# Order of the experts by their number of slots, and three reordered waits, in an attention and mixture-of-experts kernel

## What was changed

VectorE takes the first maximum of the next pair's tile 3 ahead of its copy of unit 1. TensorE forms the scores of tile 3 after seven of the nine exponentials, and those of tiles 2 and 0 after all nine. The sort key of the experts takes in their number of slots: the star stays first, the others follow with the larger first, and this adds two steps to VectorE's table work. GpSimd waits for the end of a scatter one slot later.

```diff
-ONEHOT, ... TABLES = ..., 100
+ONEHOT, ... TABLES = ..., 102
...
             def rows_out(s, rows):
                 wait_reg(pool, y_done, s + 2)
                 pool.indirect_dma_start(out_d, ..., yrow, None, ...).then_inc(sc_done, 16)
+
+            def rows_free(s):
                 wait_reg(pool, sc_done, s * 16 + 16)
                 pool.sem_inc(y_free, 1)
...
             rows_out(0, ahead_rows(0))
+            rows_free(0)
...
             def one_slot(s):
                 gather(s + 2)
+                rows_free(s - 1)
+                pool.drain()
                 rows_out(s, idx[:, 1:2])
-                pool.drain()
...
                 inverses(i, 2)
+                if not last:
+                    maxes(i + 1, first_group[:1])
                 unit(i, 1, bank(1))
                 if not last:
-                    maxes(i + 1, first_group)
+                    maxes(i + 1, first_group[1:])
...
-                begin(V.tensor_tensor(before[:, 0], over_mid(end, E), over_last(end, E), ALU.is_lt))
+                begin(V.scalar_tensor_tensor(end, least, -float(E), end, ALU.mult, ALU.add))
...
                 step(V.tensor_copy(n_sl, tmp_i[:, 1, :]))
+                step(V.scalar_tensor_tensor(rel, n_sl, -float(2 * E), end, ALU.mult, ALU.add))
+                step(V.tensor_tensor(before[:, 0], over_mid(rel, E), over_last(rel, E), ALU.is_lt))
                 step(V.tensor_tensor(before[:, 1], before[:, 0], over_mid(n_sl, E), ALU.mult))
...
                     pe.wait_ge(qk_lo, i * 2 + 4)
+                    pe.wait_ge(exp_done, i * NR + (NR - 2))
+                    scores(i + 1, un, (3,))
                     pe.wait_ge(exp_done, i * NR + NR)
-                    scores(i + 1, un, (3, 2, 0))
+                    scores(i + 1, un, (2, 0))
```

More of the change, by code:

```diff
@@ L61 @@
 RECORDS = P + E * REGION
-ONEHOT, DEST, SHIFTED, GATED, STAR, LOGITS, TABLES = (5, 34, 55), (11, 40, 64), (14, 43, 58), (17, 47, 67), 22, (44, 49), 100
+ONEHOT, DEST, SHIFTED, GATED, STAR, LOGITS, TABLES = (5, 34, 55), (11, 40, 64), (14, 43, 58), (17, 47, 67), 22, (44, 49), 102
 SPLITS = WCH // 2
```

## The program it belongs to

```
scores = q @ k.T / 8, masked by blocks of 64;  attn = softmax(scores) @ v
x  = attn as [2304, 512]
h  = x @ w_in;  s = h * softmax(h);  x = (layernorm(s) * g) @ w_out
logits = unit(x) @ unit(expert_emb).T / tau;  e = argmax(logits)
out = gate * (relu(x @ w1[e]) @ w2[e])      # only the tokens of e
```

## The kernel as it stood

| | |
|---|---|
| median of 3 runs | 664.65 us (662.42 to 667.96) |
| profiled execution | 670.95 us, span 669.2 us |
| mean granted TensorE clock | 0.985 |
| TensorE busy | 637.2 us (95%) |
| VectorE, ScalarE, GpSimd busy | 443.6, 333.0, 227.0 us |
| weight pairs loaded for the experts | 40, so 5 experts have tokens |

### Its profile

One profiled execution on the slowest core, in us unless ns is written; L12 is line 12 of the kernel. 1 busy time (PEld: TensorE's weight loads), 2 busy tenths in 40 slices (PEclk: granted clock), 3 DMA queues, 4 the chain that ended last, 5 costly groups with the idle time before them and its releaser, 6 DMA issues.

```text
span 669.2 us, 14707 instructions
## 1 busy us (share of the span) xinstructions
PE 637.2 (95%) x4214; PEld 527.8 (79%) x4215; DVE 443.6 (66%) x995; ACT 333.0 (50%) x716; POOL 227.0 (34%) x305
## 2 busy tenths in 40 slices
PE   5999999999999999999999989789999989999995
PEld 4888888888888888878888777678888867887884
DVE  6899999988558998989999857352222277273221
ACT  4788888987454454444445652342221366263211
POOL 4677777765122122211253344111111111111111
PEclk9899999999999999999999989889999999999999
DMA  6233443431301010010122141544111178141101
GB/s 194 84 100 112 137 120 105 118 104 47 126 32 64 31 63 31 32 63 32 63 73 102 52 138 35 187 143 148 60 44 47 47 256 291 57 157 32 47 32 41
DMA packets 33576, 61.02 MB, mean 91 GB/s; under 512 B 9713, under 2 KB 10865, under 8 KB 33410
## 3 DMA queue, kind: packets, MB, share of 16 engines
q1 hardware_dynamic: 29458, 49.77, 23.5%
q0 software_dynamic: 3936, 10.51, 4.8%
q10 hardware_dynamic: 144, 0.29, 0.2%
HBM read 47.24 MB, written 13.84 MB: 91 GB/s over the span
## 4 chain that ended last, share of the span: by engine, by line
PE 70%; DVE 9%; ACT 7%; issue 7%; DMA 5%; POOL 1%; ACTq 0%; DVEq 0%; SPq 0%; POOLq 0%
PE H L1463 15%; PE OE L1622 13%; PE OUT L1519 13%; PE HE L1622 11%; PE ring L1423 4%; PE O L1437 4%; ACT prob L640 4%; PE S L1405 4%; DMA raw<-in_w 3%; PE HTP L1616 2%; PE TR L1539 2%; ACT wx L734 1%; DVE nmax L882 1%; PE XTP L1600 1%; DVE nmax L875 1%
## 5 line engine op out<-in xcount | busy, mean ns | idle before, releaser
L1622 PE MATMUL OE<-wx,t_hi 128*128 (+1 forms) x320 | 104.4, 408 | 4.2 <-DVE t_lo L1286 3.2
L522 POOL TENSOR_SCALAR prob<-prob,rinv 128x512 f32<-128x512 f32 (+2 forms) x144 | 91.0, 648 | 45.2 <-DVE rinv L890 45.2
L1622 PE MATMUL HE<-wx,x_hi 128*128 (+1 forms) x320 | 101.7, 399 | 0.1
L640 ACT ACTIVATE prob<-S,nmax 128x512 f32<-128x512 f32 (+2 forms) x144 | 77.7, 561 | 29.9 <-DVE nmax L875 28.6
L1519 PE MATMUL OUT<-wx,t_hi 128*128 128x512 f32 x288 | 90.7, 396 | 1.0 <-DVE t_lo L1012 1.0
L1022 DVE SCALAR_TENSOR_TENSOR dot<-x,emb_b 128x512 bf16<-128x512 f32 x120 | 90.6, 789 | 0.0
L1463 PE MATMUL H<-wx,x_hi 128*128 128x512 f32 x288 | 81.0, 403 | 0.6 <-ACT prob L640 0.3
L783 ACT ACTIVATE scr<-HE 128x512 f32<-128x512 f32 x40 | 23.8, 596 | 99.5 <-PE HE L1622 98.3
L1622 PEld LDWEIGHTS OE<-wx,t_hi 128*128 128x128 f32 x320 | 57.9, 191 | 16.3 <-issue 4.8
L1286 DVE TENSOR_TENSOR t_lo<-HTP,t_hi 128x512 fp32r<-128x512 f32 x40 | 27.6, 690 | 61.5 <-ACT t_hi L788 61.5
L1622 PEld LDWEIGHTS HE<-wx,x_hi 128*128 128x128 f32 x320 | 58.8, 189 | 11.9 <-DVE x_lo L1281 0.5
(11 more groups left out here) (206 smaller groups left out, 1229.5 us busy)
## 6 DMA issues: line engine op xcount, KB each, us to landing
raw<-in_w SPq DMA_DIRECT2D x40, 512.0 KB, 4.7
x_rows<-x SPq DMA_DIRECT2D x18, 256.0 KB, 2.3
k_raw<-in_kT SPq DMA_DIRECT2D x15, 288.0 KB, 3.1
vm<-in_v_main SPq DMA_DIRECT2D x16, 256.0 KB, 2.6
wraw<-in_w_moe SPq DMA_DIRECT2D x16, 256.0 KB, 3.4
x_rows_ahead<-x SPq DMA_DIRECT2D x14, 256.0 KB, 2.1
q_raw<-in_qT SPq DMA_DIRECT2D x16, 144.0 KB, 3.0
q_raw<-in_qT SPq DMA_DIRECT2D x16, 128.0 KB, 2.8
```

The lines of the kernel that those rows point to most:

```text
L522: nc.gpsimd.tensor_scalar(p, p, rinv[:, r:r + 1], 1.0, ALU.mult, ALU.mult).then_inc(norm_done, 1)
L640: nc.scalar.activation(to, scores_of(name), ACT.Exp, bias=nmax[:, r:r + 1], accum_out=psum_[:, r:r + 1]).then_inc(exp_done, 1)
L1622: mm = T.matmul(to, x[:, k, :], wx[:, bass.ds(par, 1), part, chunk, :].rearrange("p o n -> p (o n)"), start=(first and n == 0), stop=(last ...
```

## Forecast, written ahead of the run

It took TensorE to bound the kernel wherever the change acts, so reordering pays only where TensorE waits. From 664.65 us it took about 2.7 us, mainly for the slots, predicting 662.0 us, range 658.5 to 666.0.

## Measured

Run time went down by 0.74%.

The changed kernel takes 660.01 us in the median of 12 runs (658.63 to 663.09), against 664.46 us (662.42 to 667.96) before: a ratio of 0.9926, estimated over all runs, with a 95% interval of 0.9903 to 0.9948, or 3.5 to 6.4 us less (4.9 us by the ratio, 4.5 us between the medians).

A forecast was written before the change was run, and what follows sets the result against it.

The forecast's parts named there:

- 3.2 us in the slots: Expert slots: larger experts first puts the single slot last, so a 5.6 us loss becomes twice 1.2, gaining 3.2 us.
- 0.5 us in the attention: Attention: TensorE hardly waits there, so the reordering gains 0 to 1.5 us, 0.5 likely.
- Its condition for the 3.2 us: Expert slots: only one of the last experts has one slot; if two do, only about 1 us is gained.
- the price it gave to an expert of one slot with another behind it: Expert slots: 5.6 us lost around a single-slot expert, which hides the next split worse than several slots (1.2 us).
- the strongest way to the other side: Attention: unit 3 waits for the later copy, 0.3 us every pair, and slots gain only 1 us: about 668 us.
- TensorE's split wait: Attention, weight load for tile 3's scores: splitting the wait gives back at most 0.1 us for each of 15 pairs.
- The maximum: Attention, VectorE: put before the 0.66 us copy, it starts no earlier to speak of and moves the copy later.
- The scatter: GpSimd's later scatter wait: releases nothing that TensorE waits for, so no gain was counted.
- The extra table steps: VectorE's table work for the sort key: two added steps, about 0.4 us, fall into an idle gap.

## Looking back

### Why the prediction was right in its total and not in most of its terms

**The main cause.** The kernel became 4.5 us faster by its medians, 4.9 us by the ratio, chiefly because the larger experts now come first, so that no slot in which weights are split follows another such slot. From the star's last slot to the last slot of all it took 130.61 us before and takes 126.67 us now; in all kernels run here with the old order it was 129.9 to 130.61 us, in all with the new one 126.31 to 126.94 us, and with the smaller experts first, three split slots in a row, 132.86 us. Two smaller terms partly cancel: a shorter end of the kernel (about 2.1 us less by the later scatter wait, about 0.6 us by the order, for which no run shows a reason) and a slower attention (1.4 us more). With the means of the old-order and new-order kernels, 130.2 and 126.6 us for the ten slots, the stages add up to 3.6 + 2.1 + 0.6 - 1.4 = 4.9 us.

That this sum meets the ratio is in part chance, because the clock differs too. The mean granted clock of a run averages 0.995 over the 12 runs of the changed kernel and 0.991 over 52 runs of the kernel before, those beside the experiments. Among runs at 0.996 or more the kernel before averages 662.0 us (11 runs) and the changed kernel 659.4 us (7); between 0.990 and 0.992 it is 665.3 us (11) and 661.3 us (4). At an equal clock the change is thus worth some 2.7 to 4 us, and whether it also raised the clock is not shown. The order alone, 4.2 us by the stages, made a kernel that was 2.3 us faster (0.7 to 3.9); where the rest goes stays open.

**What was luck.** The forecast took off 2.7 us, though its two gains, 3.2 us in the slots and 0.5 us in the attention, make 3.7 us; it gives no reason for the difference. Its condition for the 3.2 us did not hold, and on its own terms the slots were then worth about 1 us. The total came out inside the range because the slots gained more than these terms allow and because the end of the kernel, counted as nothing, made up for an attention with the wrong sign.

**The slots: the size was right, the reason was not.** The forecast's 3.2 us for the slots held only if a single expert had just one slot; with a second one it allowed about 1 us. There is a second one: the order is 5, 3, 1, 1, and still the slots gained 3.6 us. The step that failed is the price it gave to an expert of one slot with another behind it. What costs is two split slots in a row. In the kernel before they and the slots around them lost 5.6 us; in the changed kernel an expert of one slot with another behind it takes 13.6 us (629.92 to 643.51 us) where a clean slot takes 12.38 us, 1.2 us more. A split needs eight loads of 512 KB and there are four buffers: the first four loads can be made long ahead, the other four only while the split runs. Right after a split slot none is there. The loads of the kernel before, by the DMA queue's own timeline (start, time to issue):

```profile
535.80 7.08 SPq L435 DMA_DIRECT2D raw<-in_w  x4
544.50 4.87 SPq L431 DMA_DIRECT2D raw<-in_w  x4
552.53 6.87 SPq L435 DMA_DIRECT2D raw<-in_w  x4
```

And of the changed kernel:

```profile
592.82 7.09 SPq L435 DMA_DIRECT2D raw<-in_w  x4
601.47 4.69 SPq L431 DMA_DIRECT2D raw<-in_w  x4
630.65 6.98 SPq L435 DMA_DIRECT2D raw<-in_w  x4
```

Before, the first four loads for the second split go out at 544.50 us and the split begins at 549.14 us, having waited for them. After, those of the last split go out at 601.47 us and it begins at 626.26 us with its data there. In the stretch with both splits ScalarE waits 7.3 us for loads, ahead of 7 of the 16 steps. The windows of the kernel before (busy time of PE, PEld, DVE, ACT and POOL, granted clock, DMA share, GB/s):

```profile
531.00:548.00 17.00, 16.69 (x79) 13.42 (x77) 12.27 (x15) 10.69 (x13) 3.17 (x3) 1.00 0.59 199
548.00:565.00 17.00, 13.06 (x62) 10.15 (x60) 12.09 (x15) 11.18 (x14) 2.49 (x2) 1.00 0.81 281
```

At 281 GB/s, all traffic counted, the eight loads (4.19 MB) take at least 14.9 us, more than a slot's 12.38 us, so a second split in a row does not hide at that rate; in its 17 us TensorE is busy for 13.06 us. The chain of waits from 540 to 556 us has the loads in the first place:

```profile
by line: DMA raw<-in_w 35.3%; issue 17.8%; ACT wx L734 13.3%; DVE wx L1265 8.2%; PE OE L1622 6.0%; DVE t_lo L1286 4.3%; SPq L324 3.2%; SPq L431 3.1%; PE HTP L1616 2.8%; SPq L435 2.5%; DVEq L1265 1.3%; SPq L472 0.8%; SPq L331 0.6%; ACT t_hi 
```

The Trainium skill, "DMA: Bandwidth & Descriptors", section Specifications, states a limit of about 358 GB/s from HBM for one core; an estimate by that figure is 11.7 us, which would just fit into a slot. The two windows above stay below it. What holds the rate at 281 GB/s is not shown: each load also waits until VectorE has freed one of the four buffers.

**The attention: the forecast had the sign wrong.** It counted 0.5 us gained, and named as the strongest way to the other side that unit 3 would wait for the later copy, 0.3 us in every pair. That is what happens: unit 3 waits 0.26 us, and with the copy put back ahead of the maxima the period of a pair fell from 9.80 to 9.52 us and the kernel took 657.69 us, a ratio to the kernel before of 0.9895 where the change has 0.9926. So without this one edit the change would have been faster still. TensorE's split wait (the scores of tile 3 after seven of the nine exponentials) was put at up to 0.1 us a pair and measured 0.14 us (9.67 us before, 9.52 us where it is the only difference in the attention). The maximum could not start earlier because the scores were not there: VectorE now idles for 0.69 us ahead of it, time in which it used to make the copy.

**The scatter: counted as nothing, worth 2.1 us.** That nothing inside the slots waits for it was right: with the scatter edit alone the ten slots take 130.14 us, as before. What was overlooked is the last slot. There GpSimd waited for the scatter to land, drained, and left its loops only then; those branches now run while the rows are in flight. With the edit alone the end behind the last issue took 2.5 instead of 4.6 us and the kernel 662.77 us against 665.16 us. With the drain moved but the wait left, 4.3 us of the 4.6 us stayed, so it is the wait's place and not the drain. The times agree at an equal clock: between 0.993 and 0.995 the kernel before averages 664.5 us, the scatter edit alone 661.8 us and the moved drain alone 664.1 us.

**The extra table steps** were put at 0.4 us in an idle gap of VectorE, and as good as hidden they are. TensorE takes up its output products behind two waits for VectorE, on either side of these steps, at 406.08 and 416.07 us in the kernel before and at 406.18 and 416.23 us with the new order alone: 0.06 us more from the one to the other.

### What to carry to other kernels

Where work is prepared one stage ahead through few buffers, look for two preparations that follow each other: the second has no head start, and what it cost here was the wait for its loads. An engine that will wait for data should first do the work that is ready; here the reorder that put the wait first only moved idle time in front of work that another engine needed. And behind the last stage everything counts that was hidden before it: read the stretch from the last issue to the end of the span on its own.

### What the runs showed that was not expected

TensorE's granted clock fell in the first pair in some profiled runs and not in others. The windows of the kernel before:

```profile
12.00:14.00 2.00, 0.78 (x11) 0.51 (x9) 1.66 (x7) 1.44 (x8) 1.30 (x2) 1.00 0.81 215
14.00:16.00 2.00, 2.00 (x12) 1.61 (x10) 1.24 (x2) 1.33 (x5) 2.00 (x5) 0.50 0.58 150
```

0.50 is 1.2 GHz. The run with the scatter edit alone had 1.00 from 14 to 20 us, with the same attention code, and there the first pair's result was copied at 26.19 us instead of 27.62 us. TensorE had waited 1.33 and 1.22 us shortly before 14 us, in the kernel before as in the changed kernel with the old order, whose clock stayed at 1.00. Of the eight profiles, one for each kernel, four show the fall: three of the four kernels with the old attention, and the one with the copy put back; none of the three with both attention edits does. That is too few to put the 2.2 us by which the changed kernel's profile starts earlier down to the change or to rule it out; what decides the fall stays open.

Another 5.2 us of the 12.3 us between the two profiles lie in the dense layer and the star's slots. From the last copy to xT to the star's last slot it was 345.87 us before and is 340.69 us now; but the other three kernels with the old order took 340.57 to 343.10 us and the other three with a new one 340.27 to 342.98 us, so this is the profiled run of before and not the change.
